# Tiles of 500 tokens in place of 480 in an agent-attention and two-layer kernel

**Profile.** How to read it: one execution, slowest core, us unless ns; L and a number is a source line. 1 busy time by engine, 2 the same in 40 slices (tenths; PEclk the granted TensorE clock), 3 DMA queues, 4 the chain that set the end, 5 groups by cost and what they waited for, 6 DMA issues and landing times.

```text
span 1227.1 us, 14141 instructions
## 1 busy us (share of the span) xinstructions
PE 1208.0 (98%) x4401; PEld 767.8 (63%) x4401; DVE 1030.4 (84%) x1033; ACT 1093.0 (89%) x1225; POOL 481.5 (39%) x300
## 2 busy tenths in 40 slices
PE   8889999999999999999999999999999999999998
PEld 2767666666666666666666666666666666666665
DVE  3698989888988988988898898898889889888850
ACT  4489999999999999999999999999999999999973
POOL 0002444344434434434443443444344344344345
PEclk9899999999999999999999999999999999999999
DMA  8840000000000000000000000000000000000000
GB/s 316 298 128 25 1 9 9 0 8 8 0 8 8 0 8 8 8 0 8 8 0 8 8 0 8 8 8 0 8 8 0 8 8 8 0 8 9 1 9 16
DMA packets 8891, 30.06 MB, mean 24 GB/s; under 512 B 1128, under 2 KB 5032, under 8 KB 6952
## 3 DMA queue, kind: packets, MB, share of 16 engines
q1 hardware_dynamic: 8872, 29.82, 6.7%
HBM read 23.42 MB, written 6.39 MB: 24 GB/s over the span
## 4 chain that ended last, share of the span: by engine, by line
PE 93%; DVE 4%; issue 1%; DMA 1%; ACT 1%; SPq 0%; POOL 0%; DVEq 0%; ACTq 0%
PE acc L498 27%; PE acc L442 26%; PE hid L470 7%; PE hid L472 7%; PE hid L471 7%; PE hid L430 7%; PE hid L431 7%; PE acc L364 1%; PE hid L340 1%; DVE work L742 1%; DVE work L730 1%; DVE work L760 1%; PE hid L348 1%; DMA work<-kT 0%; PE hid L325 0%
## 5 line engine op out<-in xcount | busy, mean ns | idle before, releaser
L802 POOL TENSOR_TENSOR work<-work 128x960 f32<-128x960 f32 x208 | 371.4, 1786 | 528.7 <-DVE work L760 516.0
L442 PE MATMUL acc<-work,wout_sb 128*128 128x480 f32 x832 | 371.8, 569 | 3.1 <-DVE work L760 3.1
L498 PE MATMUL acc<-work,wout_sb 128*128 128x480 f32 x832 | 368.3, 565 | 0.7 <-DVE bias L755 0.7
L730 DVE TENSOR_TENSOR work<-work,hid 128x960 f32<-128x960 f32 x208 | 240.0, 1154 | 86.4 <-ACT work L575 83.9
L760 DVE SCALAR_TENSOR_TENSOR work<-work,coef 128x960 f32<-128x960 f32 x208 | 252.4, 1214 | 34.0 <-ACT work L597 34.0
L742 DVE SCALAR_TENSOR_TENSOR work<-work,coef_den 128x960 f32<-128x960 f32 x208 | 264.1, 1270 | 0.0
L735 DVE SCALAR_TENSOR_TENSOR work<-work,coef,hid 128x960 f32<-128x960 f32 x208 | 252.5, 1214 | 6.5
L589 ACT ACTIVATE work<-work,c_den,coef_den 128x960 f32<-128x960 f32 x208 | 248.6, 1195 | 2.0 <-DVE work L742 2.0
L594 ACT ACTIVATE work<-hid 128x960 f32<-128x960 f32 x208 | 203.4, 978 | 50.2 <-PE hid L472 50.2
L575 ACT ACTIVATE work<-hid,coef 128x960 f32<-128x960 f32 x208 | 240.7, 1157 | 0.0
L470 PE MATMUL hid<-x_hi,win_hi 128*128 128x480 f32 x416 | 237.5, 571 | 0.0
(11 more groups left out here) (92 smaller groups left out, 618.3 us busy)
## 6 DMA issues: line engine op xcount, KB each, us to landing
outT<-y_out SPq DMA_DIRECT2D x26, 240.0 KB, 2.0
work<-v SPq DMA_DIRECT2D x6, 1024.0 KB, 7.1
work<-qT SPq DMA_DIRECT2D x12, 480.0 KB, 3.5
work<-kT SPq DMA_DIRECT2D x5, 1024.0 KB, 7.4
w_in_sb<-w_in SPq DMA_DIRECT2D x2, 1024.0 KB, 12.9
wout_sb<-w_out SPq DMA_DIRECT2D x2, 1024.0 KB, 6.7
work<-kT SPq DMA_DIRECT2D x2, 256.0 KB, 3.5
work<-kT SPq DMA_DIRECT2D x1, 512.0 KB, 6.1
```

What stands on the lines that cost most here:

```text
L442: mm = nc.tensor.matmul(acc1[:, 0:TILE], wout1_sb[:, 2 * po + c, :], ubuf[:, (j - LAG_OUT1) % U_BUFS, c, :], start=(po == 0 and c == 0), s ...
L498: mm = nc.tensor.matmul(acc2[:, 0:TILE], wout2_sb[:, 2 * po + c, :], rbuf[:, (j - LAG_OUT2) % R_BUFS, c, :], start=(po == 0 and c == 0), s ...
L730: nc.vector.tensor_tensor(u, u, h, ALU.mult).then_inc(v_ready, 1)
L802: nc.gpsimd.tensor_tensor(r, r, r, ALU.mult).then_inc(sq_ready, 1)
```

**Timings so far.**

| what | value |
|---|---|
| median of 3 runs | 1228.17 us (1227.99 to 1229.02) |
| the profiled execution, its span | 1228.92 us, 1227.1 us |
| mean granted clock of TensorE | 0.994 of full speed |
| TensorE matmul busy | 1208.0 us (98%) |
| VectorE, ScalarE, GpSimd busy | 1030.4 (84%), 1093.0 (89%), 481.5 us (39%) |
| chain that ended last | TensorE 93%, VectorE 4%, ScalarE 1% |
| TensorE busy from 1190 to 1228 us | 33.76 of 38.00 us |

**Computes.**

```python
def sm(a, b):                       # softmax of scaled scores
    s = scale * (a @ b.transpose(0, 2, 1))
    e = np.exp(s - s.max(-1, keepdims=True))
    return e / (e.sum(-1, keepdims=True) + 1e-09)
x = sm(q, agents) @ (sm(agents, k) @ v)
h = x @ moe_w_in                    # 128 -> 2048
P = a[0] + a[1]*h + a[2]*h*h + a[3]*h*h*h
Q = 1.0 + abs(b[0])*abs(h) + abs(b[1])*h*h
x = (P / (Q + 1e-6)) @ moe_w_out    # 2048 -> 128
r = np.maximum(x @ moe2_w_in, 0.0)
out = (s * r*r + b) @ moe2_w_out
```

**Patch.** A tile is 500 tokens in place of 480, in four blocks of 125. There are 25 tiles in place of 26; 12500 queries are computed, the last 20 of which are zeros added on the host, and their outputs are not stored. The queries' scores take 12 full steps of two tiles in place of 12 full ones and a half one. The number of tiles is odd, so that the last store stands alone, and 24 slots in place of 16 are peeled ahead of the drain.

```diff
-TILE = 480
-BLK = 120
-TILES = N_TOK // TILE
+TILE = 500
+BLK = 125
+TILES = -(-N_TOK // TILE)
+N_PAD = TILES * TILE
...
-            for n in range(SLOTS - BODY, SLOTS + LAG_OUT2):
+            for n in range((SLOTS // BODY - 1) * BODY, SLOTS + LAG_OUT2):
                 peeled(n)
...
-                sp.dma_start(q_ring[:, n % R_BUFS, 0:end - first], qT[:, first:end]).then_inc(q_landed[n % R_BUFS], 16)
+                sp.dma_start(q_ring[:, n % R_BUFS, :], qT[:, first:first + 2 * TILE]).then_inc(q_landed[n % R_BUFS], 16)
...
+            def store_last(t):
+                sp.wait_ge(y_out_ready, t + 1)
+                sp.dma_start(outT[:, t * TILE:N_TOK], y_out[:, t % 2, 0:N_TOK - t * TILE]).then_inc(y_stored[t % 2], 16)
...
-                    if first == LAG_HID2 - 1:
-                        q_step(Q_STEPS - 1)
...
-                    if first == LAG_HID2 - 1:
-                        q_copy(Q_STEPS - 1)
...
+    q_pad = np.zeros((N_PAD - N_TOK, D), np.float32)
...
-        "qT": x["q"][0].T, "kT": np.concatenate([k_main, k_rest, k_rest], axis=1),
+        "qT": np.concatenate([x["q"][0], q_pad]).T, "kT": np.concatenate([k_main, k_rest, k_rest], axis=1),
```

More of the change, by code:

```diff
@@ L90 @@
 Q_STEPS = TILES // 2
-assert Q_STEPS == LAG_HID2 + 1
+assert Q_STEPS == LAG_HID2 and 2 * Q_STEPS == TILES - 1
 def build(nc, qT, kT, v, v_rest, agT, w_in1, w_out1, a, b, w_in2, w_out2, s2, b2, outT):
@@ L234, in half_blocks @@
             return min(KC, KBLKS - c * KC) // 2
-        def step_blocks(n):
-            return min(2, TILES - 1 - 2 * n) * TB
         def runs(first, lag):
@@ L260, in load_q @@
             def load_q(n):
-                first, end = (2 * n + 1) * TILE, min(2 * n + 3, TILES) * TILE
+                first = (2 * n + 1) * TILE
                 if n < R_BUFS:
@@ L314, in _ @@
                     store_y(i * 2 + k, k)
-            for k in range(2):
-                sp.wait_ge(y_stored[k], 16 * (TILES // 2 + 1))
+            store_last(TILES - 1)
+            sp.wait_ge(y_stored[0], 16 * ((TILES + 1) // 2 + 1))
+            sp.wait_ge(y_stored[1], 16 * (TILES // 2 + 1))
         @block.tensor
@@ L334, in q_step @@
                 pe.wait_ge(q_landed[n % R_BUFS], 16 * (n // R_BUFS + 1))
-                q_scores(q_ring[:, n % R_BUFS, :], n % 2, step_blocks(n))
+                q_scores(q_ring[:, n % R_BUFS, :], n % 2, 2 * TB)
             def q_turn(count):
@@ L543, in q_copy @@
             def q_copy(n):
-                blocks = step_blocks(n)
+                blocks = 2 * TB
                 act.wait_ge(qs_ready, n + 2)
```

**After the run.** Run time stayed within half a per cent, up by 0.38%.

The kernel after the change takes 1233.12 us (median of 6 runs, 1232.12 to 1234.55), against 1228.56 us of the kernel before in the same comparison (6 runs, 1227.06 to 1231.1). The ratio is 1.0038, with a 95% interval of 1.0025 to 1.0050: 3.1 to 6.1 us slower, 4.6 us by the medians. The time lies outside the forecast range.

What follows compares the result with a forecast made beforehand. TensorE was taken to bound the kernel: 25 tiles at 1132.7 us replace 26 at 1132.8 us, and the drain grows by perhaps 0.2 us. The forecast was no change, 1228.7 us, range 1224 to 1231.5 us.

Steps and rivals of the forecast that it cites:

- The price of a tile: TensorE's full stretch: 26 tiles of 43.57 us (1132.8 us) become 25 of 45.3 us (1132.7 us), with the matmul overhead fixed.
- the case that it grows with them: TensorE's rounded matmuls: overhead grows with the columns, a slot takes 5.615 us, 25 tiles 1134.2 us, 1.4 us more.
- ScalarE and VectorE grow by at most 4% and stay off the path.: Per slot, both engines grow by at most 4%, as TensorE does, and do not set the time.
- The way to the faster side: Rounded matmul's 0.218 us is a floor 500 columns fit under: slot 5.523 us, kernel about 1212 us; faster by over 0.2%: 0.21.

**Why the prediction was wrong.**

I forecast no change, 1228.7 us; 1233.12 us were measured against 1228.56 us, 0.25 to 0.50% slower. The main cause: a larger tile lengthens the first fourteen slots, before the pipeline runs full (the fill), and the last fourteen, while it runs empty, and the tile less shortens only what lies between. With TensorE given dummy work in its waits, so that its clock stayed at full where the chain of the fill runs through it, the fill took 73.31 us with 500 columns and 71.16 us with 480, 2.15 us more. In the traced executions of the kernels before and after, the full pipeline took 1050.0 us in place of 1051.5 us and the end behind it 49.88 us in place of 48.05 us, together 0.3 us more. In that pair a longer stretch at TensorE's lower clock (a dip) comes on top, 2.0 us, so that the fill there went from 72.6 to 76.5 us, 3.9 of the 4.5 us by which the profiled span grew.

- **The price of a tile.** This is the step of the sum that failed. I priced 26 tiles at 43.57 us and 25 at 45.3 us, 0.1 us less in all, since I took what lies on top of a rounded matmul's columns (0.018 us) as fixed; the case that it grows with them was worth 1.4 us to me. A tile took 45.393 us, 4.2% more, as the columns: 25 tiles make 1134.8 us against 1133.0 us for 26 of 43.577 us, 1.8 us more. The other case was the right one, and a little too small. The Trainium skill, page "TensorE: Matmul & The Clock Gate", Part 1 ("Wait — 56ns, not 53.3ns?"), gives about 2.5 ns per matmul as a fixed cost on top of the columns. The trace does not agree for these rounded operands, with 17 ns of 217 on top at 480 columns and 18 ns of 227 at 500, and the measurement decides. The 1.8 us are 0.16% of the whole, as are the 20 zero queries of the columns; a kernel that left them out in the last tile was 1.7 us shorter behind the fill. I had counted on the tile less to give that back, and without a fixed part in a matmul it does not.
- **"ScalarE and VectorE grow by at most 4% and stay off the path."** True between 600 and 1100 us, where TensorE is busy 500.00 of 500 us with either size. False in the fill, whose last 32.5 us are VectorE's passes one behind the other; they became 33.5 us, with dummy work for TensorE or without. A sum of TensorE's tiles has no term for such waits. The columns cost 2.15 + 0.3 us in all and the sum with the measured tile holds 1.8 of them, so about 0.6 us were missing for this reason; that is a difference and was not measured by itself.
- **The clock.** The forecast left it out. Behind a wait of 1.8 us for VectorE, TensorE's granted clock fell to its lower level, 1.2 GHz, for 3.3 us before and for 10.1 us after; the score matmuls that hold up the second output weights then took 3.25 us in place of 1.63. A kernel with the same fill and only the last tile narrower got 3.4 us of the lower clock there, and its fill took 74.5 us: the longer dip is worth 2.0 us in the profiled execution. The Trainium skill, page "TensorE: Matmul & The Clock Gate", Part 1 ("What's actually happening"), says of a kernel's first matmuls that the number of them that run at the lower clock varies from run to run of the same kernel. These traces show the like in the middle of a kernel: the same fill instructions got 10.1 us of it and 3.4 us.
- **The way to the faster side** was a floor of 0.218 us under a rounded matmul. It does not exist: with 500 columns they take 0.227 us.

Together: 2.15 us of columns in the fill (1.9 us between the two traces with the same short dip), 0.3 us behind it and, in the profiled execution, 2.0 us of the longer dip. With the columns alone the kernel would have taken 1228.56 + 2.45 = 1231.0 us by estimate, still within the forecast range of 1224 to 1231.5 us; what took it out of the range is the rest. For the medians the cause of this rest stays open. Against the median of 35 later runs of the kernel before, 1229.20 us, the loss is 3.9 us and the rest 1.5 us. Whether 500 columns get the longer dip more often than 480 was not tested: the mean granted clock of the runs was 0.994 with both, and single executions of the kernel before lay between 0.990 and 0.999. Among runs with a mean clock of 0.993 or 0.994 the spans of the kernel after are still 3.9 us longer (mean of 5 runs 1231.3 us, of 25 runs before 1227.4 us), so that this mean does not tell where a dip lies and what it costs.

**What to carry to other kernels.**

A pipeline's fill and its end have a fixed number of steps, so a larger tile lengthens them by its columns while the tile saved shortens only the full pipeline (here 2.15 and 1.8 us against 1.5 us): price the three by themselves, the fill by the engine that sets it. A cost on top of the columns that was read at one size is not known to be fixed; where a sum turns on it, measure it at a second size first. An almost full TensorE over the whole span does not mean that it sets the first slots; look at the chain of waits of that stretch. Where a clock dip lies on a chain that holds up a transfer, compare kernels by the length of that stretch in several traces before giving its difference to the change.

**What the runs showed of the hardware.**

The stretch at TensorE's lower clock moved when the wait ahead of it was filled with work: with 500 columns and dummies in the third and fourth slots it came behind the next wait of 1.33 us, and lasted 6.7 us there (granted 0.51). Only with that wait filled too was the clock 1.00 from the first slot to 104 us. With 480 columns and the same dummies it was 1.00 to 96 us, and then fell behind a wait of 1.29 us for VectorE (0.56 from 96.8 to 100.7 us). What the lower clock costs hangs on the place: where TensorE's work held up a transfer, 10.1 us of it in place of 3.4 us went with 2.0 us more; in the part of the fill that VectorE sets, 32.47 us were measured with such a stretch and without.

A rounded matmul's time on top of its columns was no fixed price: its mean went from 0.2170 to 0.2267 us with 4.2% more columns, and the whole tile, 80 rounded matmuls and 64 records of fp32 ones, became 4.2% longer.
